# Weight loads of a gated MoE layer put in the order of their use, and attention's loads and first steps reordered, in a fused float32 kernel

## The diff under test

The MoE's weights are loaded in the order in, in, out, in, out, in, out, out. A load of `w_in` is now 256 columns for all 512 rows (two chunks of hidden units) where it was 128 rows for all columns, so that a stage needs only the loads of its own chunk, and TensorE waits for those alone. GpSimd's splits begin behind step 9 and not step 5. In the queue, the load of keys 3 stands before the spread of means 0, the V of pair 3 is loaded before the keys and queries of pair 4, later V loads stand before the queries, the first weight load moves from before queries 3 to behind pair 2's spread of means, the others follow as listed, and the small constants move to pair 4. VectorE, ScalarE and TensorE take the operations of the first six steps in another order. No operation is added or removed.

```diff
--- before.py
+++ after.py
@@ -60,8 +60,9 @@
 
     with ExitStack() as ctx:
 
-        SPLIT_ATTN = 16
-        SPLIT_STEP = 5
+
+        W_LOADS = [("in", 0), ("in", 1), ("out", 0), ("in", 2), ("out", 1), ("in", 3), ("out", 2), ("out", 3)]
+        SPLIT_STEP = 9
         HID_STEP = 20
         COLS_STEP = GPP * (NPAIR - 2)
 
@@ -217,6 +218,7 @@
         o_dma = sem("o_dma")
 
         out_rows = out.rearrange("b s d -> (b s) d")
+        w_in_rows = w_in.rearrange("(k p) n -> p k n", p=P)
         w1_cols = w_ch1.rearrange("(c p) f -> p c f", p=P)
 
         def v_windows_in(p):
@@ -272,12 +274,18 @@
         def weight_quarter(u):
 
             n, q = u // 4, u % 4
+            kind, i = W_LOADS[n]
             src = wst[:, n % 2, 256 * q:256 * (q + 1)]
-            if n < KD:
-                c = slice(2 * q, 2 * q + 2)
-                return win[:, c, n, 0], win[:, c, n, 1], src.rearrange("p (c n) -> p c n", c=2)
-            c, r = 2 * (n - KD) + q // 2, slice(256 * (q % 2), 256 * (q % 2) + 256)
+            if kind == "in":
+                c = slice(2 * i, 2 * i + 2)
+                return win[:, c, q, 0], win[:, c, q, 1], src.rearrange("p (c n) -> p c n", c=2)
+            c, r = 2 * i + q // 2, slice(256 * (q % 2), 256 * (q % 2) + 256)
             return wout[:, c, 0, r], wout[:, c, 1, r], src
+
+        def w_ready(kind, c):
+
+
+            return 4 * (W_LOADS.index((kind, c // 2)) + 1)
 
 
 
@@ -387,11 +395,13 @@
 
                 if n >= 2:
                     sp.wait_ge(w_done, 4 * (n - 1))
-                if n < 4:
-                    for c in (slice(0, 512), slice(512, 1024)):
-                        sp.dma_start(wst[:, n % 2, c], w_in[P * n:P * (n + 1), c]).then_inc(w_in_sem[n % 2], 16)
+                kind, i = W_LOADS[n]
+                if kind == "in":
+                    for c in (slice(0, 2), slice(2, 4)):
+                        sp.dma_start(wst[:, n % 2].rearrange("p (k n) -> p k n", k=KD)[:, c],
+                                     w_in_rows[:, c, 2 * P * i:2 * P * (i + 1)]).then_inc(w_in_sem[n % 2], 16)
                 else:
-                    r = 2 * P * (n - 4)
+                    r = 2 * P * i
                     for c in range(2):
                         sp.dma_start(wst[:, n % 2, 512 * c:512 * (c + 1)],
                                      w_out[r + P * c:r + P * (c + 1), :]).then_inc(w_in_sem[n % 2], 16)
@@ -433,25 +443,27 @@
             load_k(2)
             load_v(1)
             load_q(2)
+            load_k(3)
             load_vsum(0)
-            load_k(3)
             load_v(2)
             load_vsum(1)
-            load_w(0)
             load_q(3)
-            sp.dma_start(rows[0:KD], g_ln.rearrange("(c p) -> c p", p=P)).then_inc(consts_in, 16)
-            sp.dma_start(rows[KD:KD + 3 * KF], conv_w.rearrange("i (c p) -> (i c) p", p=P)).then_inc(consts_in, 16)
+            load_v(3)
             for p in range(2, NPAIR):
 
                 if p + 2 < NPAIR:
                     load_k(p + 2)
+                if 3 < p + 1 < NPAIR:
+                    load_v(p + 1)
+                if p + 2 < NPAIR:
                     load_q(p + 2)
-                if p + 1 < NPAIR:
-                    load_v(p + 1)
                 load_vsum(p)
-                for n in {2: (1,), 4: (2,), 5: (3,), 6: (4,)}.get(p, ()):
+                for n in {2: (0,), 3: (1,), 5: (2,), 6: (3,)}.get(p, ()):
                     load_w(n)
-            for n in range(5, 8):
+                if p == 4:
+                    sp.dma_start(rows[0:KD], g_ln.rearrange("(c p) -> c p", p=P)).then_inc(consts_in, 16)
+                    sp.dma_start(rows[KD:KD + 3 * KF], conv_w.rearrange("i (c p) -> (i c) p", p=P)).then_inc(consts_in, 16)
+            for n in range(4, 8):
                 load_w(n)
             for l in range(NLOAD):
                 load_a(l)
@@ -705,19 +717,19 @@
             key_max(2)
             score_max(3)
             row_sums(2)
+            window_keys(2)
             score_max(4)
+            row_sums(3)
             means_out(1)
-            window_keys(2)
-            row_sums(3)
+            score_max(5)
+            row_sums(4)
             x_low(0)
-            row_sums(4)
-            score_max(5)
             score_max(6)
             row_sums(5)
+            key_max(3)
+            window_keys(3)
             x_low(1)
             means_out(2)
-            key_max(3)
-            window_keys(3)
             for n in range(6, NG):
                 p, t = n // GPP, n % GPP
                 if n + 1 < NG:
@@ -963,17 +975,18 @@
             exps(3)
             probs_out(1)
             exps(4)
+            queries(2)
             probs_out(2)
-            queries(2)
             exps(5)
             probs_out(3)
             x_high(1)
-            x_high(2)
-            probs_out(4)
             for n in range(6, NG):
                 p, t = n // GPP, n % GPP
                 exps(n)
-                if t == 0 and n > 6:
+                if n == 6:
+                    probs_out(4)
+                    x_high(2)
+                elif t == 0:
                     x_high(n - 2)
                 if t == 2:
                     x_high(n - 3)
@@ -1287,11 +1300,22 @@
             block_means(1)
             scores(4)
             probs_t(1)
+            queries_t(2)
+            probs_t(2)
+            scores(5)
             outputs(0)
             outputs(1)
-            for n in range(3, NG):
+            scores(6)
+            outputs(2)
+            probs_t(3)
+            keys_t(3)
+            block_means(2)
+            probs_t(4)
+            outputs(3)
+            for n in range(5, NG):
                 p, t = n // GPP, n % GPP
-                probs_t(n - 1)
+                if n > 5:
+                    probs_t(n - 1)
                 if t == 0 and p < NPAIR - 1:
                     queries_t(p + 1)
                 if n + 2 < NG:
@@ -1299,8 +1323,8 @@
                 if t == 1 and p + 1 < NPAIR:
                     block_means(p + 1)
                 if n >= HID_STEP:
-                    pe.wait_ge(w_done, min(8 * (n - HID_STEP + 1), SPLIT_ATTN))
                     if n == HID_STEP:
+                        pe.wait_ge(w_done, w_ready("in", 0))
 
                         pe.wait_ge(cols_done, 1)
                         pe.wait_ge(x_done, GPP * PPB)
@@ -1323,7 +1347,7 @@
 
                 b, c = s // KF, s % KF
                 pe.wait_ge(hg_done, s + 1)
-                pe.wait_ge(w_done, SPLIT_ATTN + 4 * (c // 2 + 1))
+                pe.wait_ge(w_done, w_ready("out", c))
                 vh, vl = wout[:, c, 0], wout[:, c, 1]
                 for i in tiles:
                     if c == 0:
@@ -1359,6 +1383,7 @@
                     pe.wait_ge(x_done, NG)
                 if s - 1 in TOK_TILE:
                     pe.wait_ge(xr_done, max(TOK_TILE[s - 1].values()))
+                pe.wait_ge(w_done, w_ready("in", s % KF))
                 hidden(s, range(KD))
                 if s - 1 in TOK_TILE:
                     pe.wait_ge(xr_done, max(TOK_TILE[s - 1].values()) + 1)
```

## What the kernel has to compute

```python
def _attn_ref(q, k, v):                       # q, k, v: (2, 8, 768, 64)
    block, window = (32, 16)
    k_sum = k.reshape(B, H, nb, block, D).max(axis=3)
    v_sum = v.reshape(B, H, nb, block, D).mean(axis=3)
    scores_l = scale * np.matmul(q, k.transpose(0, 1, 3, 2))
    mask_l = np.abs(pos[:, None] - pos[None, :]) < window
    scores_s = scale * np.einsum('bhsd,bhnd->bhsn', q, k_sum) + np.log(block)
    scores_all = np.concatenate([np.where(mask_l, scores_l, -1e9), scores_s], axis=-1)
    a = softmax(scores_all)                   # 1e-9 added to the sum
    return np.matmul(a, np.concatenate([v, v_sum], axis=2))
def _moe_ref(x, w_in, conv_w, w_out):         # w_in (512, 1024), w_out (1024, 512)
    h = np.maximum(x @ w_in, 0.0)
    conv_out = sum(conv_w[k] * hp[:, k:k + S, :] for k in range(3))   # hp: h padded by one token
    return (h * sigmoid(conv_out)) @ w_out
def _moe2_ref(x, g_ln, w_ch1, w_ch2):         # w_ch1 (512, 2048), w_ch2 (2048, 512)
    xn = (x - mu) / np.sqrt(var + 1e-06) * g_ln
    return x + np.maximum(xn @ w_ch1, 0.0) @ w_ch2
```

## Baseline

| what | value |
|---|---|
| time, median of 3 runs | 476.18 us (475.31 to 477.38) |
| the profiled execution: its own time, its span | 475.21 us, 473.4 us |
| busy: PE / PEld | 460.6 us (97%) / 406.7 us (86%) |
| busy: DVE / ACT / POOL | 279.6 us (59%) / 200.7 us (42%) / 264.3 us (56%) |
| PE busy in 40 slices of 11.8 us, in tenths | 8879989999999999999999999999999999999997 |
| TensorE clock granted, same slices | 9997999999999999999999999999999999999999 |
| DMA engines busy, same slices | 9889972122000200001122112211020112220003 |
| chain that ended last, share of the span | PE 87%, DVE 4%, SPq 4%, DMA 2%, issue 2% |

### Profiler output for the unedited kernel

How to read it: one execution, slowest core, us unless ns; L and a number is a source line. 1 busy time by engine, 2 the same in 40 slices (tenths; PEclk the granted TensorE clock), 3 DMA queues, 4 the chain that set the end, 5 groups by cost and what they waited for, 6 DMA issues and landing times.

```text
span 473.4 us, 8640 instructions
## 1 busy us (share of the span) xinstructions
PE 460.6 (97%) x3143; PEld 406.7 (86%) x3143; DVE 279.6 (59%) x625; ACT 200.7 (42%) x499; POOL 264.3 (56%) x409
## 2 busy tenths in 40 slices
PE   8879989999999999999999999999999999999997
PEld 7657667989899898889889888989898999898985
DVE  4876996788655896884664444367662333243333
ACT  3875888643335666534423342423410331233110
POOL 3656989999504100067988778790015488788100
PEclk9997999999999999999999999999999999999999
DMA  9889972122000200001122112211020112220003
GB/s 223 177 212 218 222 171 80 46 66 69 1 0 2 88 0 1 1 0 44 46 89 90 46 45 90 89 44 46 1 111 22 54 38 89 89 64 28 0 1 133
DMA packets 60678, 33.61 MB, mean 71 GB/s; under 512 B 44608, under 2 KB 53852, under 8 KB 60636
## 3 DMA queue, kind: packets, MB, share of 16 engines
q1 hardware_dynamic: 59068, 32.66, 24.7%
q10 hardware_dynamic: 1568, 0.39, 0.4%
HBM read 28.72 MB, written 3.15 MB: 67 GB/s over the span
## 4 chain that ended last, share of the span: by engine, by line
PE 87%; DVE 4%; SPq 4%; DMA 2%; issue 2%; ACT 1%; POOL 1%; DVEq 0%; POOLq 0%; ACTq 0%
PE two L1430 9%; PE two L1429 9%; PE two L1428 9%; PE two L1405 8%; PE two L1408 8%; PE two L1407 8%; PE two L1266 5%; PE two L1268 5%; PE two L1267 5%; PE two L1335 5%; PE two L1336 5%; PE two L1334 5%; DMA vW<-vs 2%; PE two L1251 2%; DVE kW L615 1%
## 5 line engine op out<-in xcount | busy, mean ns | idle before, releaser
L1405 PE MATMUL two<-combo,wa 128*128 128x384 f32 x224 | 75.8, 339 | 0.1
L1408 PE MATMUL two<-combo,wa 128*128 128x384 f32 x224 | 75.4, 337 | 0.0
L1430 PE MATMUL two<-wv,h 128*128 128x512 f32 x192 | 75.4, 393 | 0.0
L1429 PE MATMUL two<-wv,h 128*128 128x512 f32 x192 | 75.3, 392 | 0.0
L1407 PE MATMUL two<-combo,wa 128*128 128x384 f32 x224 | 75.2, 336 | 0.0
L1428 PE MATMUL two<-wv,h 128*128 128x512 f32 x192 | 75.0, 391 | 0.0
L557 POOL TENSOR_TENSOR asum<-wst 128x256 f32<-128x256 f32 x26 | 22.8, 877 | 92.5 <-PE two L1268 50.2
L586 POOL TENSOR_TENSOR wa<-wst,wa 128x256 fp32r<-128x256 f32 x39 | 29.7, 791 | 43.2 <-ACT wa L1046 43.2
L551 POOL TENSOR_TENSOR wa<-asum,wa 128x256 fp32r<-128x256 f32 x52 | 44.3, 852 | 4.3
L1266 PE MATMUL two<-xT,win 128*128 128x384 f32 x128 | 43.5, 340 | 0.0
L1405 PEld LDWEIGHTS two<-combo,wa 128*128 128x128 f32 x224 | 42.0, 188 | 1.7 <-issue 0.6
(11 more groups left out here) (114 smaller groups left out, 986.9 us busy)
## 6 DMA issues: line engine op xcount, KB each, us to landing
wst<-in_moe_w_ch SPq DMA_DIRECT2D x26, 512.0 KB, 3.3
vW<-in_v SPq DMA_DIRECT2D x16, 240.0 KB
kn<-in_k SPq DMA_DIRECT2D x15, 192.0 KB, 3.5
qn<-in_q SPq DMA_DIRECT2D x15, 192.0 KB, 3.7
out<-y SPq DMA_DIRECT2D x11, 256.0 KB, 2.0
wst<-in_moe_w_in SPq DMA_DIRECT2D x8, 256.0 KB, 3.2
wst<-in_moe_w_out SPq DMA_DIRECT2D x8, 256.0 KB, 2.8
vW<-vs SPq DMA_DIRECT2D x16, 72.0 KB
```

Source lines behind the costliest of these rows:

```text
L1405: nc.tensor.matmul(o, wk[:, 0, kk], ck[:, 0, kk], start=(first and kk == 0), stop=False, skip_group_check=True)
L1408: ins = nc.tensor.matmul(o, wk[:, 1, kk], ck[:, 0, kk], start=False, stop=(kk == 1), skip_group_check=True)
L1429: nc.tensor.matmul(o, hi, vl, start=False, stop=False, skip_group_check=True)
L1430: ins = nc.tensor.matmul(o, lo, vh, start=False, stop=(f == NFP - 1 and c == 1), skip_group_check=True)
```

## A guess before measuring

The prediction took attention's start to be bound by the order of the DMA queue and later time by TensorE; 2.7 us from the stall plus 0.5 us from keys and clock gave 3.2 us, so 473.0 us, range 470.6 to 476.0.

## Measured

New time over old: 0.9947, so faster.

The changed kernel takes 473.29 us (median of 10 runs, 471.95 to 474.10), the kernel before 475.31 us (median of 10). The ratio is 0.9947, with a 95% interval of 0.9931 to 0.9963: about 2.5 us faster by the ratio, 2.0 us by the two medians. The profiled execution took 473.34 us, its span 471.6 us.

What follows compares the result with a forecast made beforehand.

Steps and rivals of the forecast that it cites:

- a removed stall: Between step 5's and step 6's outputs, 5.81 us apart against 3.10 us per later step: 2.7 us lost, to be removed.
- the clock and earlier keys: In attention, keys moved ahead in the queue and less time at TensorE's low clock may add 0.5 us.
- What is gained in attention reaches the end whole.: From 80 us on TensorE is busy 19.99 of 20 us, so an earlier end of attention should reach the end whole.
- the 17 quarters left to split after attention have slack: After attention, 17 quarters instead of 13 are split beside a TensorE that needs them in order; these splits have slack.
- V of pair 3 comes about 5 us earlier, which removes the 2.7 us.: At steps 5 to 6, V issued ahead of all but the queries, about 5 us earlier, removes the 2.7 us lost.
- A weight load less in the queue keeps the gain later.: Up to pair 5's spread means, one 512 KB weight load less, 2.4 us at 214 GB/s, can keep the gain later.
- Less time at the low clock adds something.: In attention, less time at TensorE's low clock, together with the keys moved ahead, may add 0.5 us.
- The other side: V before the queries waits for outputs, holding all behind it; a new stall as large gives 478.9 us; chance of slower 0.08.

## Review

### Why the prediction was right, and where its reasons were not

**The outcome.** The forecast was 473.0 us, 3.2 us less than 476.18 us, with 2.7 us from a removed stall and 0.5 us from the clock and earlier keys. Measured was 473.29 us, ratio 0.9947 (0.9931 to 0.9963), about 2.5 us less than before. **The main cause is the new order in which attention's loads (and the small constants) are issued: alone, on the kernel before, with weights, splits and steps untouched, it gave 474.06 us, ratio 0.9953 (0.9934 to 0.9971).** The weights' new order and later splits alone gave 0.9998 (0.9975 to 1.0020), and the changed kernel with the first six steps in their old order 0.9939 (0.9916 to 0.9961). So neither of the other two parts is needed for most of the gain, and the weights' part does not pay by itself; the new order of the first steps was not measured alone. Part of the hit is luck. The forecast started from 476.18 us, and ten runs put the kernel before at 475.31 us, from which the same sum gives 472.1 us; the fall was 2.0 to 2.5 us, not 3.2.

**"What is gained in attention reaches the end whole."** Right. In 14 profiled executions of different kernels, the time less the start of attention's last output was 387.75 to 387.97 us: 475.21 - 87.24 before, 473.34 - 85.43 after, 472.00 - 84.23 with the weights later still. It also confirms that the 17 quarters left to split after attention have slack, since even 20 cost nothing.

**"V of pair 3 comes about 5 us earlier, which removes the 2.7 us."** The size nearly held at this step, the reason did not. V was issued 6.15 us earlier and step 6's output came 2.60 us earlier, but 1.09 us of that was there at step 5 already (29.83 for 30.92 us). Between the two steps, where the forecast had its 2.7 us, 1.51 us went (4.30 us for 5.81), as the wait for V became a longer wait for the spread. But with V of pair 3 moved alone the kernel before took 475.63 us (0.9985), and step 6 came at 36.91 us, 0.18 us later, waiting 2.75 us for the spread block means. With V of pair 3 alone put back, the changed kernel took 473.74 us (0.9935). Where a wait for that spread ends right before step 6, its output comes 3.9 to 4.5 us behind the issue, wherever V stands. The exception is the kernel with the queries put back ahead of V for later pairs: 5.14 us (28.82 to 33.96 us), with an issue that took 2.96 us itself.

| kernel | spread issued, us | step 6's output, us |
|---|---|---|
| before | 32.80 | 36.73 |
| V of pair 3 moved alone | 32.38 | 36.91 |
| weights' part alone | 31.03 | 34.99 |
| changed, V of pair 3 back | 30.85 | 34.78 |
| changed, keys 3 back | 30.69 | 34.66 |
| changed | 29.93 | 34.13 |

Two things have left the queue ahead of the spread, whose issue came forward by 2.87 us: a weight load (0.99 us of issue, at 23.43 us in the trace of before) and the constants (1.37 us from first to last):

```profile
25.52 1.00 SPq L442 DMA_DIRECT2D rows<-in_moe_g_ln  x1
26.57 0.32 SPq L443 DMA_DIRECT2D rows<-in_moe_conv_w  x1
```

Keys 3 gave nothing by then, though its issue now fills most of a time in which the queue stood idle: the spread before this one, of pair 1, was issued at 21.01 us, 0.26 us later than before (20.75). The rest is that issue itself, 1.64 us where it took 2.63 us, for which no run shows the cause. That the weight load and the constants are behind most of the 2.87 us is read from the two traces; the constants were not moved alone.

**"A weight load less in the queue keeps the gain later."** Half right: the gain shrank from 3.30 us at step 7 (37.82 for 41.12) to 1.36 us at step 12, and ended at 1.81 us in the profiled executions. The forecast had one weight load less ahead of all spreads of means up to pair 5's. That holds for pairs 2, 3 and 5 but not for pair 4, whose first step is step 12: the second weight load now stands right behind pair 3's spread, where no weight load stood before, so two stand ahead of pair 4's spread in both kernels. That spread was issued only 0.25 us earlier, those of pairs 3 and 5 by 2.41 and 1.75 us. In the changed kernel, then in the kernel before:

```profile
41.56 1.16 SPq L401 DMA_DIRECT2D wst<-in_moe_w_in  x2
...
49.80 1.70 SPq L391 DMA_DIRECT2D vW<-vs  x2
```

```profile
50.05 1.66 SPq L383 DMA_DIRECT2D vW<-vs  x2
```

The queue issues without a pause up to 67 us, and after each early step the next pair's V or means are not there. What was won at step 6 alone was mostly taken back so: the spread put ahead of the queries won 2.14 us there and ended 0.31 us ahead; a kernel with 12 thrown-away transposes in the wait before step 6 won 1.25 us at step 7 and nothing in time (0.9951). Taking weight loads out of the way of steps 9 to 12 did keep it: 472.07 us, ratio 0.9921 (0.9898 to 0.9944), step 12 3.13 us earlier and the end 1.20 us earlier than in the changed kernel. It is the fastest kernel measured here, though its interval overlaps that of the changed kernel.

**"Less time at the low clock adds something."** Right: the kernel before had a granted clock of 0.50 from 35 to 40 us and 0.83 from 40 to 45 us, the changed one 0.66 and 1.00. Step 7 came 4.39 us after step 6 before and 3.69 us after it now; the difference of 0.70 us is what took the gain from 2.60 to 3.30 us. The forecast's 0.5 us for this and for the keys together was probably too small. Counted as 5 us times one less the granted clock, over the windows of attention, the low clock stood for 3.4 us in the kernel before and 1.7 us in the changed one. The 14 profiled executions all but sort by that sum:

| sum, us | profiled kernels | step 23's output, us |
|---|---|---|
| 0 | 2 | 84.23 to 85.17 |
| 1.7 | 5 | 85.12 to 86.42 |
| 3.4 | 6 | 87.24 to 88.80 |
| 6.8 | 1 | 92.96 |

It differs between executions of one kernel too. With the transposes in, six executions with a mean clock of 1.00 took 472.34 to 473.13 us, the other six, at 0.995 or 0.996, 473.45 to 475.89 us. So a part of the 1.81 us between two single profiles is the clock, and with it how often a kernel falls into the low one: 1 of 10 executions of the changed kernel had a mean clock under 0.995, and 44 of 77 of the kernel before, in the three sets beside the experiments. It is not the whole gain. With attention's load order changed alone, the executions at 0.996 took 474.44 us on average (5), those of the kernel before beside them at 0.996 took 475.40 us (9), still 0.96 us apart. How much of the gain is waits and how much the clock behind them is not separated further.

**The other side.** The forecast's rival was that V ahead of the queries, waiting for outputs, would hold up everything behind it. V does not wait in the changed kernel's queue. A block of that kind is real, though: with the old order of loads and the splits from step 9, the queue stood 2.20 us at a weight load whose buffer was not free, then 1.58 and 10.02 us ahead of the next two, and the kernel took 480.78 us, 1.0071 of before. By this run, splits from step 9 need the weight loads moved as well; the change does both.

**What stays open.** Which move within the load order pays is not settled: put back one at a time, V of pair 3 (0.9935), queries ahead of V (0.9951) and keys 3 (0.9936) each left the gain within its interval. The constants alone, sets of two, and the new order of the first steps alone were not tried. One profiled execution is also a weak witness at this size: the kernel with keys 3 put back was profiled at 476.20 us and has a median of 473.66 us.

### What to carry to other kernels

Where one queue issues back to back, read what stands ahead of the transfer that ends the wait, not ahead of the one that the longest wait names: here V's wait was 1.57 us, and moving V alone turned it into a wait of 2.75 us for the next transfer. A stall removed early is kept only if the loads further back also arrive earlier, so look two or three waits on, and move what has slack (here weights for a later layer) behind all of them. And compare single profiles only with their granted clock beside them: 31 executions of the kernel before lay between 474.54 and 479.47 us. When work that was moved later sits in front of urgent work on the same engine, its operands must surely be there: a split that waited 6.25 us for its weights undid a lead of 4.72 us.

### What the runs showed of the hardware

The price of a stall is more than its length. TensorE's granted clock fell, between its levels of 2.4 and 1.2 GHz, right behind stretches in which the engine had stood partly idle: 0.56 from 55 to 60 us after 0.75 of 5 us busy, 0.50 from 55 to 60 us after 2.96 of 5 us busy, 0.66 from 35 to 40 us after 3.33 of 5 us. With 12 thrown-away transposes ahead of the same output (4.79 of 5 us busy) it stayed at 1.00. But it does not follow every such stretch: with the weight loads and splits moved later TensorE was busy only 2.95 of 5 us from 30 to 35 us, with a wait of 2.05 us, and the clock stayed at 1.00 from 35 to 40 us. Likewise 3.22 of 5 us busy in the kernel before was followed by 0.50, and 3.21 of 5 us with keys 3 put back by 1.00. The Trainium skill (TensorE: Matmul & The Clock Gate, What's actually happening) calls the low rate the default, from which activity releases the engine. The run with the transposes fits that but does not prove it, as the clock stayed high in other kernels without them.

A pair of transfers of 72 KB in a loaded queue took about 4 us from issue to use (29.93 to 34.13 us), and a weight load 6.2 us (47.37 to 53.56 us), where the page before gives 3.2 us as the median of such loads to landing.
